# The x tiles of the rounds turned by VectorE and through memory, and k's low half moved to GpSimd and ScalarE

**Trace summary.** How to read it: one execution, slowest core, us unless ns; L and a number is a source line. 1 busy time by engine, 2 the same in 40 slices (tenths; PEclk the granted TensorE clock), 3 DMA queues, 4 the chain that set the end, 5 groups by cost and what they waited for, 6 DMA issues and landing times.

```text
span 603.5 us, 8501 instructions
## 1 busy us (share of the span) xinstructions
PE 591.1 (98%) x2946; PEld 500.7 (83%) x2946; DVE 304.2 (50%) x713; ACT 243.8 (40%) x537; POOL 250.6 (42%) x246
## 2 busy tenths in 40 slices
PE   8799999999999999989999999999999999999997
PEld 7798888888888888878888887888888888888886
DVE  6589699667879896552231115862231323231012
ACT  3677675665657574524534445221121111111010
POOL 6555387668585777545676666300000000000000
PEclk9899999999999999999999999999999999999999
DMA  6654547474554432233554554220220112010001
GB/s 144 152 122 91 138 122 179 98 179 117 130 144 119 123 106 70 80 95 105 142 142 139 153 152 112 78 77 1 78 62 0 70 44 87 9 71 0 1 0 71
DMA packets 107804, 57.42 MB, mean 95 GB/s; under 512 B 54644, under 2 KB 96116, under 8 KB 107764
## 3 DMA queue, kind: packets, MB, share of 16 engines
q1 hardware_dynamic: 103264, 55.07, 34.3%
q10 hardware_dynamic: 4500, 1.84, 1.2%
HBM read 50.59 MB, written 9.44 MB: 99 GB/s over the span
## 4 chain that ended last, share of the span: by engine, by line
PE 90%; DVE 4%; ACT 3%; issue 1%; DMA 1%; POOL 1%; ACTq 0%; DVEq 0%
PE ps L706 27%; PE ps L707 27%; PE ps L708 27%; PE ps L805 5%; PE ps L770 2%; PE ps L783 1%; ACT probs L1094 1%; PE ps L728 1%; POOL w_lo_a L627 1%; ACT qT_hi L1055 1%; DMA stage<-in_moe_w_ch 0%; DVE probs L1359 0%; ACT probsT L1104 0%; DVE x L1605 0%; DVE qT_lo L1385 0%
## 5 line engine op out<-in xcount | busy, mean ns | idle before, releaser
L627 POOL TENSOR_TENSOR w_lo_a<-stage,w_hi_a 128x512 fp32r<-128x512 f32 x94 | 124.5, 1345 | 32.6 <-ACT w_hi_a L1045 31.9
L706 PE MATMUL ps<-xT_hi,w_hi_a 128*128 128x512 f32 (+1 forms) x240 | 93.7, 390 | 1.9 <-DVE hT_lo L1473 1.7
L1588 DVE SCALAR_TENSOR_TENSOR hT_lo<-ps,hT_hi 128x512 fp32r<-128x512 f32 x36 | 24.9, 691 | 136.8 <-ACT hT_hi L1215 136.8
L708 PE MATMUL ps<-xT_hi,w_lo_a 128*128 128x512 f32 (+1 forms) x240 | 93.4, 389 | 0.0
L707 PE MATMUL ps<-xT_lo,w_hi_a 128*128 128x512 f32 (+1 forms) x240 | 93.4, 389 | 0.0
L706 PE MATMUL ps<-w_hi_a,hT_hi 128*128 128x512 f32 x232 | 92.4, 398 | 0.0
L708 PE MATMUL ps<-w_hi_a,hT_lo 128*128 128x512 f32 x232 | 90.5, 390 | 0.0
L707 PE MATMUL ps<-w_lo_a,hT_hi 128*128 128x512 f32 x232 | 90.5, 390 | 0.0
L1215 ACT ACTIVATE hT_hi<-ps 128x512 fp32r<-128x512 f32 x36 | 21.5, 598 | 167.8 <-PE ps L708 167.8
L1377 DVE STREAM_TRANSPOSE probsT<-probs 32x256 f32<-32x256 f32 (+1 forms) x212 | 70.6, 333 | 8.4 <-ACT probs L1094 5.6
L1094 ACT ACTIVATE probs<-probs,neg_max 128x256 f32<-128x256 f32 (+1 forms) x96 | 46.4, 485 | 38.0 <-DVE neg_max L1359 37.9
(11 more groups left out here) (133 smaller groups left out, 1031.4 us busy)
## 6 DMA issues: line engine op xcount, KB each, us to landing
stage<-in_moe_w_ch SPq DMA_DIRECT2D x120, 256.0 KB, 3.0
vt<-in_v SPq DMA_DIRECT2D x12, 256.0 KB, 3.3
q_blk<-q_laid SPq DMA_DIRECT2D x12, 256.0 KB, 4.0
x_spill<-xc SPq DMA_DIRECT2D x12, 256.0 KB, 2.0
out<-x SPq DMA_DIRECT2D x12, 256.0 KB, 2.1
q_raw<-in_q SPq DMA_DIRECT2D x6, 256.0 KB, 3.2
q_laid<-in_q SPq DMA_DIRECT2D x48, 32.0 KB, 2.7
k_laid<-in_k SPq DMA_DIRECT2D x48, 32.0 KB, 2.9
```

Of the source, the lines that this page charges most:

```text
L627: nc.gpsimd.tensor_tensor(w_lo(u), stage[:, u % 3, :], w_hi(u).bitcast(F32), ALU.subtract).then_inc(split, 1)
L706: pe.matmul(dst, a_hi, b_hi, start=first, stop=False)
L708: return pe.matmul(dst, a_lo, b_hi, start=False, stop=last)
L1588: V.scalar_tensor_tensor(hT_lo[:, f % 2, :], ps[:, H2_BANK + f % 2, :], 0.0, hT_hi[:, f % 2, :].bitcast(F32), ALU.max, ALU.subtract).then_ ...
```

**Timings so far.**

- median of 3 runs: 603.64 us (603.0 to 605.15)
- the profiled execution, its own time: 605.35 us
- its span: 603.5 us
- TensorE busy: 591.1 us, 98%
- VectorE busy: 304.2 us, 50%
- ScalarE busy: 243.8 us, 40%
- GpSimd busy: 250.6 us, 42%
- granted TensorE clock: 0.997 of full speed
- `turn_k`'s 128x512 transpose on VectorE (line 1398): 0.67 us

**Task.**

```python
scores = np.matmul(q, k.transpose(0, 1, 3, 2)) / np.sqrt(D) + bias   # B=2, H=8, S=768, D=64
a = np.exp(scores - max); a = a / (np.sum(a) + 1e-9)
x = np.matmul(a, v)                                  # gathered to (2, 768, 512)
xn = (x - mu) / np.sqrt(var + 1e-6) * g_ln
x = x + np.maximum(xn @ w_ch1, 0.0) @ w_ch2          # 512 -> 2048 -> 512
# ... then the token mixing and a second MLP
```

**Patch.** The x tiles from the fifth on are no longer turned by TensorE. VectorE centres them in four column groups, in an order that its 32x32 block transpose can turn; ScalarE stores the turned blocks to memory (`spill_x`), SyncE loads them back into place (`place_x`), in the room of a later x tile, and ScalarE and VectorE take the halves from there (`place_hi`, `place_lo`). k's low half leaves VectorE: GpSimd subtracts in place (`k_diff`) and ScalarE copies the difference to the other half's rows (`k_lo`); `k_hi` comes one round sooner. In the rounds in which VectorE takes the MLP's low half (`relu_lo`), even steps take it before the centring.

```diff
@@ SyncE
-                    sp.wait_ge(kT_ready, n)
+                    sp.wait_ge(*k_done(n - 1))
...
+            def place_x(n):
+                sp.wait_ge(x1_spilled, 16 * (n - CT + 1))
+                for b in range(LANES):
+                    sp.dma_start(x1_landing(n)[b * GLOB:(b + 1) * GLOB].rearrange("p (i f) -> p i f", i=LANES),
+                                 x1_spill[n - CT, :, :, b].rearrange("i c f -> c i f")).then_inc(x1_placed, 16)
...
+                    if u == unit_at(PAIRS * (n + 1) + 2) + 1:
+                        place_x(n)
@@ GpSimd
+            def k_diff(n, units_done):
+                pool.wait_ge(k_hi_stacked, n - T + 1)
+                for a in range(2):
+                    rows = slice(a * D, (a + 1) * D)
+                    if a:
+                        pool.wait_ge(split, units_done)
+                    c = nc.gpsimd.tensor_tensor(k_blk[rows], k_blk[rows], k_half[a][rows, n % 2, :, P:W].bitcast(F32),
+                                                ALU.subtract)
+                c.then_inc(k_diffed, 1)
...
                         q_lo(g // PAIRS + 1)
+                    if g % PAIRS == 0 and T <= g // PAIRS + 1 < TT:
+                        k_diff(g // PAIRS + 1, AHEAD + 2 * (g - ALONE + 1))
@@ TensorE
-                if extra_of(g)[0] and g < STEPS + PAIRS:
-                    if last_extra > 0:
-                        wait_extra(last_extra)
-                    extra(g)
-                    last_extra = g
@@ ScalarE
+            def k_lo(n):
+                act.wait_ge(k_diffed, n - T + 1)
+                for a in range(2):
+                    here, there = slice(a * D, (a + 1) * D), slice((1 - a) * D, (2 - a) * D)
+                    c = nc.scalar.copy(k_half[a][there, n % 2, :, P:W], k_blk[here])
+                c.then_inc(k_stacked, 1)
+            def spill_x(n):
+                act.wait_ge(one.xc_ready, n + 1)
+                act.dma_start(x1_spill[n - CT].rearrange("i c b f -> (i c) b f"),
+                              xc[:, 0, :].rearrange("p (b f) -> p b f", b=LANES)).then_inc(x1_spilled, 16)
+            def place_hi(n):
+                act.wait_ge(x1_placed, 16 * LANES * (n - CT + 1))
+                nc.scalar.copy(xt_tile(xT_hi, (n // CT) % 2, n % CT).rearrange("p a (i r) -> p a i r", r=GLOB), x1_turned(n)
+                               ).then_inc(one.xT_hi_ready, 1)
...
-                if r:
-                    extra(g)
+                if g % PAIRS == 1 and CT <= g // PAIRS - 1 < TT:
+                    spill_x(g // PAIRS - 1)
+                if g % PAIRS == 0 and T <= g // PAIRS + 1 < TT:
+                    k_hi(g // PAIRS + 1)
                 if g % PAIRS == 1 and T <= g // PAIRS + 1 < TT:
                     q_hi(g // PAIRS + 1)
-                    k_hi(g // PAIRS + 1)
+                    k_lo(g // PAIRS + 1)
+                if g % PAIRS == 2 and g // PAIRS - 1 == TT - 1:
+                    place_hi(TT - 1)
...
                     split_hi(next(units))
+                if g % PAIRS == 2 and CT <= g // PAIRS - 1 < TT - 1:
+                    place_hi(g // PAIRS - 1)
@@ VectorE
-            def k_lo(n):
-                dve.wait_ge(k_hi_stacked, n - T + 1)
-                for a in range(2):
-                    here, there = slice(a * D, (a + 1) * D), slice((1 - a) * D, (2 - a) * D)
-                    c = V.tensor_tensor(k_half[a][there, n % 2, :, P:W], k_blk[here],
-                                        k_half[a][here, n % 2, :, P:W].bitcast(F32), ALU.subtract)
-                c.then_inc(kT_ready, 1)
...
-                V.scalar_tensor_tensor(xc_of(n), x[:, n, :], moments[:, n, 0:1], gain[:],
-                                       ALU.subtract, ALU.mult).then_inc(one.xc_ready, 1)
+                if n < CT:
+                    V.scalar_tensor_tensor(xc_of(n), x[:, n, :], moments[:, n, 0:1], gain[:],
+                                           ALU.subtract, ALU.mult).then_inc(one.xc_ready, 1)
+                else:
+                    from_x, from_gain = (t.rearrange("p (a b c) -> p b a c", a=KC, c=GLOB) for t in (x[:, n, :], gain[:]))
+                    for b in range(LANES):
+                        c = V.scalar_tensor_tensor(xc[:, 0, b * P:(b + 1) * P].rearrange("p (a c) -> p a c", a=KC),
+                                                   from_x[:, b], moments[:, n, 0:1], from_gain[:, b],
+                                                   ALU.subtract, ALU.mult)
+                    c.then_inc(xc_centered, 1)
+                    dve.wait_ge(xc_centered, n - CT + 1)
+                    V.transpose(xc[:, 0, :], xc[:, 0, :]).then_inc(one.xc_ready, 1)
...
+            def place_lo(n):
+                dve.wait_ge(one.xT_hi_ready, n + 1)
+                rows = "p a (i r) -> p a i r"
+                V.tensor_tensor(xt_tile(xT_lo, (n // CT) % 2, n % CT).rearrange(rows, r=GLOB), x1_turned(n),
+                                xt_tile(xT_hi, (n // CT) % 2, n % CT).rearrange(rows, r=GLOB).bitcast(F32), ALU.subtract
+                                ).then_inc(one.xT_lo_ready, 1)
...
                         add_bias(g + 1)
-                    extra(g)
                 else:
                     if g % PAIRS == 0 and T <= g // PAIRS + 1 < TT:
                         turn_q(g // PAIRS + 1)
                         turn_k(g // PAIRS + 1)
-                    if g % PAIRS == 2 and T <= g // PAIRS + 1 < TT:
-                        k_lo(g // PAIRS + 1)
                     if g % PAIRS == 0 and g <= STEPS:
                         finish_tile(g // PAIRS - 1)
-                    extra(g)
+                    if g % PAIRS == 2 and CT <= g // PAIRS - 1 < TT:
+                        place_lo(g // PAIRS - 1)
                     if g + 1 < STEPS:
                         add_bias(g + 1)
+                    if not pool_has(r):
+                        relu_lo(r)
                     if g % PAIRS == 0 and g <= STEPS:
                         center_tile(g // PAIRS - 1)
-                if not pool_has(r):
+                if not pool_has(r) and g % 2:
                     relu_lo(r)
```

More of the change, by code:

```diff
@@ L112, in build @@
         x_spill = nc.dram_tensor("x_spill", (CT, P // GLOB, GLOB, P // GLOB, P), F32, kind="Internal").ap()
+        x1_spill = nc.dram_tensor("x1_spill", (TT - CT, LANES, GLOB, LANES, P), F32, kind="Internal").ap()
         dense_x = nc.dram_tensor("dense_x", (B, H, T, P, D), F32, kind="Internal").ap()
@@ L233, in build @@
         k_hi_stacked = sem("k_hi_stacked")
+        k_diffed = sem("k_diffed")
+        k_stacked = sem("k_stacked")
         q_lo_ready = sem("q_lo_ready")
@@ L305, in build @@
         last_done = sem("last_done")
+        xc_centered = sem("xc_centered")
+        x1_spilled = sem("x1_spilled")
+        x1_placed = sem("x1_placed")
         fed = sem("fed")
@@ L380, in xc_of, with x1_landing, x1_turned, k_done @@
             return xc[:, n % 2 if n < CT else 0, :]
+        def x1_landing(n):
+            return x[:, n + 1, :] if n + 1 < TT else h_full[:]
+        def x1_turned(n):
+            return x1_landing(n).rearrange("p (i a r) -> p a i r", i=LANES, a=KC)
+        def k_done(n):
+            return (kT_ready, n + 1) if n < T else (k_stacked, n - T + 1)
         def outside_window(eng):
@@ L514, in unit_at @@
                 return min((g + 1) // 2, AHEAD) if g < ALONE else min(AHEAD + 2 * (g - ALONE), UNITS1)
+            def place_x(n):
[3 more added lines that the diff above has]
+                                 x1_spill[n - CT, :, :, b].rearrange("i c f -> c i f")).then_inc(x1_placed, 16)
             for u in range(len(units)):
+                for n in range(CT, TT):
+                    if u == unit_at(PAIRS * (n + 1) + 2) + 1:
+                        place_x(n)
                 for n in range(1, TT):
@@ L638, in window @@
                 i = n % T
-                pool.wait_ge(kT_ready, n)
+                pool.wait_ge(*k_done(n - 1))
                 if n >= 2:
@@ L660, in q_lo @@
                                         ALU.subtract).then_inc(q_lo_ready, 1)
+            def k_diff(n, units_done):
[7 more added lines that the diff above has]
+                c.then_inc(k_diffed, 1)
+                pool.wait_ge(k_diffed, n - T + 1)
             def patch_v(n):
@@ L753, in scores @@
                         pe.wait_ge(q_lo_ready, n - T + 1)
-                    pe.wait_ge(kT_ready, n + 1)
+                    pe.wait_ge(*k_done(n))
                     if n:
@@ L920, in _ @@
             scores(ALONE + 1)
-            last_extra = -1
             for r in range(1, ROUNDS + 1):
@@ L1443, in center_tile @@
                 dve.wait_ge(moments_ready, n + 1)
-                if n >= 2:
-                    dve.wait_ge(one.xc_turned, n - 1 if n <= CT else n)
+                if 2 <= n <= CT:
+                    dve.wait_ge(one.xc_turned, n - 1)
+                elif n > CT:
+                    dve.wait_ge(x1_spilled, 16 * (n - CT))
                 if n == 0:
```

(4 more changed lines are left out.)

**Estimate beforehand.** The prediction took TensorE to bound the rounds: about 5 us won on TensorE, about 13 us lost to VectorE's overruns in six tiles, shaded to 608 us, range 597.5 to 615.

**Outcome.** Slower: a run takes 3.8% more time than it did.

The kernel got slower: 626.7 us (625.38 to 627.92) against 603.64 us, a ratio of 1.0384 with a 95% interval of 1.0366 to 1.0402.

What follows compares the result with a forecast made beforehand.

Steps and rivals of the forecast that it cites:

- TensorE saves four transposes a tile: Eight x tiles in the rounds no longer cost TensorE four transposes each, 0.45 us on the chain: about 3.6 us saved.
- the 1.7 us wait for hT_lo: At the end of attention, VectorE's subtraction ahead of the last tile's centring frees most of TensorE's 1.7 us wait.
- Four operations behind a busy GpSimd: In six tiles with a new k, VectorE's four centring operations cost about 4.5 us instead of 0.75 to 1.86.
- a slack of some 2 us: Some 2 us are free around turn_two; the added 4 to 4.5 us overrun that by 2 to 2.5 us per tile.
- about 13 us lost, less 5 won: Overruns in six tiles lose about 13 us; TensorE's saved transposes and hT_lo wait win back about 5 us.
- The shading from 611 to 608 us: The final estimate was shaded to 608 us, since not every VectorE operation would meet GpSimd.
- The other side: VectorE's short operations find GpSimd idle, slack swallows the extra 1.5 us, time ends at 598.5 us; chance of faster 0.35.

**Why the prediction was wrong.**

The prediction gave slower as the likelier outcome, for the reason that the runs bear out, but put the time at 608 us and the top of its range at 615 us; 626.7 us were measured.

The main cause is that the four new centring operations and GpSimd's new `k_diff` were put in the same place. In one tile with both, the four operations took 5.05 us; in the next tile, without `k_diff`, 1.15 us. VectorE's turn of the probabilities came late by that, and TensorE waited 14.6 us for it in five places. With the centring as one operation, and everything else of the change left in, the kernel took 606.2 us; with k's part undone instead, 609.0 us; with the x part undone, 602.9 us.

Point by point:

- TensorE saves four transposes a tile, about 3.6 us, and the 1.7 us wait for hT_lo: right. That wait is gone from the page, and both terms are needed to balance the two spans.
- Four operations behind a busy GpSimd cost about 4.5 us: right, 3.75 to 5.25 us in the six tiles with a new k.
- TensorE would wait for what overruns a slack of some 2 us, 2 to 2.5 us in each of six tiles, about 13 us: nearly right as a wait. It was 2.19 to 3.31 us in five of the six, 14.6 us; the sixth, with half the attention, had none.
- A tile loses that wait and no more, "about 13 us lost, less 5 won": here it failed. The prediction took TensorE to bound the rounds, so that it would go on at full speed after each wait. From one tile's centring to the next the five tiles took 32.0 to 33.6 us instead of 27.7 to 28.1 us: 4.0 to 5.8 us lost in each, 23.9 us in all. VectorE's added time went into the tile nearly whole.
- On TensorE the part beyond the waits shows as a slow clock, for which the sum had no term: in each of the five places it went on for 5 to 7.6 us at 0.52 to 0.68 of its clock on average, and lost 11.7 us by that. With that term the sum comes to 21.0 us against a measured 21.3 us in the spans.
- The shading from 611 to 608 us, because not every operation would meet GpSimd, went the wrong way: in the tiles that counted nearly every one did.

The slow clock by itself is the smaller part of the miss. With 2.62 us of idle products put ahead of the values in each of the five places, the kernel took 623.6 us, 3.1 us less, though it did more. The clock held in three places; the tiles behind them became 0.2, 1.1 and 3.0 us shorter, and still took 3.8, 4.1 and 2.9 us longer than before, more than the 2 to 2.5 us of the prediction. In four of the five tiles of the change VectorE waited for TensorE only 0.4 to 1.3 us: there VectorE, with ScalarE's work between its steps, set the pace, and TensorE's slow stretches hid behind it. Only after the last place, where VectorE waited 4.4 us for it, did TensorE set the pace. So the 11.7 us are what TensorE lost in these stretches, not what a steady clock would give back.

The other side, that the slack would swallow the extra work and the time end at 598.5 us, did not come about in any run that kept the x part. Even with one centring operation the kernel took 606.2 us, more than the kernel before; 3.6 us of waiting for the probabilities stayed, with one slow stretch (0.57 from 212 to 216 us). Which part of the way through memory leaves this rest was not tried. One thing the trace shows and no run separated: x's low half, which was taken from PSUM in 0.69 us, takes 1.55 to 1.60 us in the five tiles of the change, now that VectorE reads both operands from SBUF.

**What to carry to other kernels.**

Count operations, not elements, where VectorE reads two SBUF operands beside a busy GpSimd: each may wait for a whole GpSimd operation, so an operation cut in four can wait four times. Cutting a transpose cost little here, 0.89 against 0.71 us. When two changes each look harmless, look at whether they land in the same round: here one alone cost nothing, the other 5 us, and both 23 us. And do not take the engine with the fullest row for the one that sets the pace: measure from one step of a stage to its next turn on the other engines too. VectorE was busy for half of the span, but in these tiles its steps, with ScalarE's between them, filled nearly the whole time, so what was added to them came out of no slack.

**What the runs showed of the hardware that was not expected.**

- A wait of 2.2 to 3.3 us on TensorE was followed each time by 5 to 7.6 us at 0.52 to 0.68 of the clock on average. Shorter ones differed: 1.7 us at the end of attention in the kernel before left the clock at 1.00, and so did 0.90 us and 0.49 us in the run with idle products; 1.14 us and 1.72 us in that run did not. The Trainium skill's page "TensorE: Matmul & The Clock Gate", section "What's actually happening", has the two levels of 1.2 and 2.4 GHz and says that idle time brings the lower one; the rows agree in so far as each fall here came after a wait. Why 1.14 us brought one and 1.7 us did not stays open.
- VectorE's block transposes did not wait for GpSimd: 0.71 us for 128x512, as against 0.67 us in the kernel before, and 0.89 us for four of 128x128, both while GpSimd worked.
- Back-to-back operations of VectorE do not keep SBUF for themselves: in a tile of the change (four operations in 5.05 us) one of GpSimd's four operations, two weight splits and the two of `k_diff`, passed with each of VectorE's four.
